# The last 64 columns of w2 as one block of high and low parts, with the search's steps moved along the second product

## The edit

The weights w2 are kept as 320 high columns and 320 low columns beside each other, the low ones with the last 64 first. So columns 256 to 384 hold the high and the low part of the last 64 output columns, and one block with two passes gives high by h in 64 rows and low by h in the other 64. VectorE moves the second half beside the first and adds them; ScalarE and VectorE make the high and low parts in 64 rows, and VectorE copies each to the other 64. This block goes first (q = 0), and the other two follow. The search's counts and spreads come after 10, 12, 12, 9, 9 and 12 matmuls of the second product, in place of 12 each. The gate product takes its blocks in the order 0, 2, 1 in all calls but those of the first product. The loads of w2 are one transfer each instead of two.

```diff
-    W2 = sb("W2", [P, M1, 2, XW], F32R)
+    W2 = sb("W2", [P, M1, 2 * DM], F32R)
...
-        if lo is None:
+        if piece[0] == "w2":
+
+            eng.tensor_tensor(lo[:, :, 0:TAIL], src[:, :, DM - TAIL:], hi[:, :, DM - TAIL:].bitcast(F32), ALU.subtract)
+            lo, src, hi = lo[:, :, TAIL:], src[:, :, 0:DM - TAIL], hi[:, :, 0:DM - TAIL]
+        elif lo is None:
...
-            sp.dma_start(dst[:, :, 0:DM], src).then_inc(inc, 16)
-            sp.dma_start(dst[:, :, DM:XW], src[:, :, DM - TAIL:DM]).then_inc(inc, 16)
+            sp.dma_start(dst, w2_rows[bass.ds(w2_row + a * P, b * P), :].rearrange("(k p) n -> p k n", p=P)).then_inc(inc, 16)
...
-        def x2_part(p, j):
-            dve.wait_ge(x2_hi_ready, 3 * p + j + 1)
-            dve.tensor_tensor(x2_lo[:, j, :], ps[j][:, 0:CAP], x2_hi[:, j, :].bitcast(F32),
-                              ALU.subtract).then_inc(x2_lo_ready, 1)
+        def tail_sum(p):
+
+            dve.wait_ge(f2_done, 3 * p + 1)
+            need(dve, prod_ready, M2 * p)
+            dve.tensor_copy(prod[0:TAIL, 0, :], ps[0][TAIL:P, 0:CAP]).then_inc(tail_moved, 1)
+            dve.wait_ge(tail_moved, p + 1)
+            dve.tensor_tensor(ps[0][0:TAIL, 0:CAP], ps[0][0:TAIL, 0:CAP], prod[0:TAIL, 0, :], ALU.add).then_inc(tail_summed, 1)
+
+        def x2_part(p, q):
+            if q == 0:
+                tail_sum(p)
+            dve.wait_ge(x2_hi_ready, 3 * p + q + 1)
+            if q == 0:
+
+                dve.tensor_copy(x2_hi[TAIL:P, 2, :], x2_hi[0:TAIL, 2, :].bitcast(F32))
+                dve.tensor_tensor(x2_lo[0:TAIL, 2, :], ps[0][0:TAIL, 0:CAP], x2_hi[0:TAIL, 2, :].bitcast(F32),
+                                  ALU.subtract).then_inc(tail_low, 1)
+                dve.wait_ge(tail_low, p + 1)
+                dve.tensor_copy(x2_lo[TAIL:P, 2, :], x2_lo[0:TAIL, 2, :].bitcast(F32)).then_inc(x2_lo_ready, 1)
+            else:
+                dve.tensor_tensor(x2_lo[:, q - 1, :], ps[q][:, 0:CAP], x2_hi[:, q - 1, :].bitcast(F32),
+                                  ALU.subtract).then_inc(x2_lo_ready, 1)
...
-        def x2_part(p, j):
-            act.wait_ge(f2_done, 3 * p + j + 1)
+        def x2_part(p, q):
             need(act, v_done, M2 * p)
-            act.activation(x2_hi[:, j, :], ps[j][:, 0:CAP], ACT.Copy).then_inc(x2_hi_ready, 1)
+            if q == 0:
+                act.wait_ge(tail_summed, p + 1)
+                act.activation(x2_hi[0:TAIL, 2, :], ps[0][0:TAIL, 0:CAP], ACT.Copy).then_inc(x2_hi_ready, 1)
+            else:
+                act.wait_ge(f2_done, 3 * p + q + 1)
+                act.activation(x2_hi[:, q - 1, :], ps[q][:, 0:CAP], ACT.Copy).then_inc(x2_hi_ready, 1)
...
-        def ffn_out(p, j, k0, k1):
-            cols = slice(j * P, (j + 1) * P)
+        def ffn_out(p, q, k0, k1):
+
+            if q == 0:
+                passes = ((slice(2 * P, 3 * P), h_hi), (slice(2 * P, 3 * P), h_lo))
+            else:
+                cols, low = slice((q - 1) * P, q * P), slice(3 * P + (q - 1) * P, 3 * P + q * P)
+                passes = ((cols, h_hi), (cols, h_lo), (low, h_hi))
...
-                   (x2_lo_ready, 3 * p + 3) if f == 0 and g == 0 else None).then_inc((g_done, v_done)[g], 1)
+                   (x2_lo_ready, 3 * p + 3) if f == 0 and g == 0 else None, (0, 2, 1)).then_inc((g_done, v_done)[g], 1)
...
-            for j in range(3):
-                ffn_out(p, j, 0, M1 // 2)
+
+            for middle, whole in ((((0, 0, 5),), ((0, 5, 8), (1, 0, 2))), (((1, 2, 6),), ((1, 6, 8), (2, 0, 1))),
+                                  (((2, 1, 4),), ((2, 4, 8),))):
+                for part in middle:
+                    ffn_out(p, *part)
                 mid(n)
-                ffn_out(p, j, M1 // 2, M1)
+                for part in whole:
+                    ffn_out(p, *part)
                 end(n)
                 n += 1
```

More of the change, by code:

```diff
@@ L596, in experts @@
     Wgv = kept("Wgv", [P, 2, 5, F2], F32R)
-    RAW = 3 * XW
+    RAW = max(3 * DM, F1)
     raw = kept("raw", [P, 2, RAW], F32)
@@ L671, in experts @@
     h_done, h_hi_ready, h_lo_ready = sem("h_done"), sem("h_hi_ready"), sem("h_lo_ready")
+    tail_moved, tail_summed, tail_low = sem("tail_moved"), sem("tail_summed"), sem("tail_low")
     f2_done, x2_hi_ready, x2_lo_ready = sem("f2_done"), sem("x2_hi_ready"), sem("x2_lo_ready")
@@ L686, in n_dmas @@
     def n_dmas(piece):
-        return 2 if piece[0] == "w2" or (piece[0] == "w1" and piece[1] == 2) or (piece[0] == "gv" and piece[2] == 2) else 1
+        return 2 if (piece[0] == "w1" and piece[1] == 2) or (piece[0] == "gv" and piece[2] == 2) else 1
     n_shared, n_expert = len(SHARED_PIECES), len(EXPERT_PIECES)
@@ L721, in piece_views @@
             return W1[:, 2 * a, :], W1[:, 2 * a + 1, :] if a < 2 else None, raw[:, s, 0:F1]
-        src = raw[:, s, 0:b * XW].rearrange("p (k n) -> p k n", k=b)
-        return W2[:, a:a + b, 0, :], W2[:, a:a + b, 1, :], src
+        src = raw[:, s, 0:b * DM].rearrange("p (k n) -> p k n", k=b)
+        return W2[:, a:a + b, 0:DM], W2[:, a:a + b, DM:], src
     def split_hi(act, p, n):
@@ L762, in load @@
         else:
-            dst = raw[:, s, 0:b * XW].rearrange("p (k n) -> p k n", k=b)
-            src = w2_rows[bass.ds(w2_row + a * P, b * P), :].rearrange("(k p) n -> p k n", p=P)
-            sp.dma_start(dst[:, :, 0:DM], src).then_inc(inc, 16)
-            sp.dma_start(dst[:, :, DM:XW], src[:, :, DM - TAIL:DM]).then_inc(inc, 16)
+            dst = raw[:, s, 0:b * DM].rearrange("p (k n) -> p k n", k=b)
+            sp.dma_start(dst, w2_rows[bass.ds(w2_row + a * P, b * P), :].rearrange("(k p) n -> p k n", p=P)).then_inc(inc, 16)
     def sync(sp):
@@ L1238, in turn_x, with blocks @@
             ins.then_inc(xt_done, 1)
[L1240 to L1245, removed]
+        def blocks(out_ap, parts, cols, hi, lo, last_ready=None, order=(0, 1, 2)):
+            passes, waited = [], last_ready is None
+            for a in order:
+                passes += [(4, hi, 2), (4, lo, 2)] if a == 2 else [(2 * a, hi, a), (2 * a, lo, a), (2 * a + 1, hi, a)]
             for k, (w, x, a) in enumerate(passes):
-                if a == 2 and hi is x and last_ready is not None:
+                if a == order[2] and not waited:
                     pe.wait_ge(*last_ready)
+                    waited = True
                 ins = pe.matmul(out_ap, parts(w, cols), x[:, a, :], start=(k == 0), stop=(k == len(passes) - 1))
@@ L1268, in ffn_out @@
             for k in range(k0, k1):
[L1269 to L1273, removed]
+                if k == 0 or k > q + 4:
+                    pe.wait_ge(h_lo_ready, M1 * p + max(k, q + 4) + 1)
+                for n, (cols, x) in enumerate(passes):
+                    ins = pe.matmul(ps[q][:, 0:CAP], W2[:, k, cols], x[:, k, :], start=(k == 0 and n == 0),
+                                    stop=(k == M1 - 1 and n == len(passes) - 1))
             if k1 == M1:
```

## The computation

```python
def _moe_ref(x, w_gate, w1, w2):              # x (3072, 320), w1 (8, 320, 1024), w2 (8, 1024, 320)
    ...
    for e in range(E):
        mask = assigned == e
        h = np.maximum(x[mask] @ w1[e], 0.0)
        out[mask] = h @ w2[e]
    return out.astype(np.float32)

def _moe2_ref(x, w_gate, w_val, w_out):       # (320, 1536), (320, 1536), (1536, 320)
    gate = 1.0 / (1.0 + np.exp(-(x @ w_gate)))
    val = x @ w_val
    return (gate * val @ w_out).astype(np.float32)
```

## The kernel as it stood

| what | value |
|---|---|
| median of 3 runs | 876.18 us |
| the profiled execution's own time | 873.39 us |
| its span | 871.5 us |
| TensorE busy | 809.1 us (93%), 6536 matmuls |
| VectorE busy | 530.0 us (61%) |
| ScalarE busy | 295.9 us (34%) |
| TensorE's share of the chain that ended last | 89% |
| of it the second product (L1272) | 12% |
| mean granted clock | 0.962 of full speed |

### Its profile

One profiled execution on the slowest core, in us unless ns is written; L12 is line 12 of the kernel. 1 busy time (PEld: TensorE's weight loads), 2 busy tenths in 40 slices (PEclk: granted clock), 3 DMA queues, 4 the chain that ended last, 5 costly groups with the idle time before them and its releaser, 6 DMA issues.

```text
span 871.5 us, 17744 instructions
## 1 busy us (share of the span) xinstructions
PE 809.1 (93%) x6536; PEld 778.0 (89%) x6536; DVE 530.0 (61%) x1357; ACT 295.9 (34%) x554; POOL 133.0 (15%) x157
## 2 busy tenths in 40 slices
PE   2999999942699999999999999999999999999994
PEld 2999999941699999999999999999999999999994
DVE  6787878867657655755674576557646652652221
ACT  4455555421313421332243124213421432342221
POOL 4424343332001010101011001101010100101001
PEclk9999999955699999999999999999999999999998
DMA  6778887342302300310140013004101300320000
GB/s 115 144 156 173 172 164 161 76 122 79 117 1 74 100 23 21 108 46 23 48 123 15 8 50 122 23 3 124 45 23 48 118 13 17 102 71 24 1 1 23
DMA packets 135458, 62.63 MB, mean 72 GB/s; under 512 B 115120, under 2 KB 128688, under 8 KB 135408
## 3 DMA queue, kind: packets, MB, share of 16 engines
q1 hardware_dynamic: 132720, 53.31, 25.8%
q0 software_dynamic: 2688, 8.65, 2.7%
HBM read 52.90 MB, written 9.04 MB: 71 GB/s over the span
## 4 chain that ended last, share of the span: by engine, by line
PE 89%; DVE 5%; DMA 1%; issue 1%; ACT 1%; SPq 1%; POOL 1%; ACTq 0%; DVEq 0%; POOLq 0%
PE ps L1249 42%; PE psOut L1295 14%; PE ps L1272 12%; PE psI L473 4%; PE psR L1208 4%; PE psS L462 3%; PE psT L444 2%; PE psJ L479 2%; PE psX L504 2%; PE psE L454 1%; PE psU L489 1%; PE psX L498 1%; PE psR L1237 1%; DMA shared<-x_dram,idx 1%; PE psR L1226 1%
## 5 line engine op out<-in xcount | busy, mean ns | idle before, releaser
L1249 PE MATMUL ps<-x_hi,Wgv 128*128 128x384 f32 x960 | 266.0, 342 | 0.2
L1249 PE MATMUL ps<-x_lo,Wgv 128*128 128x384 f32 x576 | 193.8, 336 | 0.0
L1249 PEld LDWEIGHTS ps<-x_hi,Wgv 128*128 128x128 f32 x960 | 175.2, 188 | 0.9 <-DVE x_lo L966 0.9
L1295 PE MATMUL psOut<-Wo,h_hi 128*128 128x320 f32 x576 | 127.8, 308 | 0.0
L1106 ACT ACTIVATE h_hi<-ps 128x384 fp32r<-128x384 f32 x96 | 47.2, 492 | 185.9 <-DVE ps L973 185.9
L1249 PEld LDWEIGHTS ps<-x_lo,Wgv 128*128 128x128 f32 x576 | 108.3, 188 | 0.0
L1272 PE MATMUL ps<-h_hi,W 128*128 128x384 f32 x384 | 105.1, 344 | 0.0
L1295 PEld LDWEIGHTS psOut<-Wo,h_hi 128*128 128x128 f32 x576 | 99.0, 188 | 0.0
L1249 PE MATMUL ps<-x_hi,W 128*128 128x384 f32 x320 | 90.0, 346 | 0.5 <-DVE x_lo L957 0.5
L1295 PE MATMUL psOut<-Wo,h_lo 128*128 128x320 f32 x288 | 88.9, 309 | 0.0
L973 DVE TENSOR_TENSOR ps<-prod,ps 128x384 f32<-128x384 f32 x96 | 53.8, 561 | 44.9 <-PE ps L1249 42.2
(11 more groups left out here) (187 smaller groups left out, 1235.9 us busy)
## 6 DMA issues: line engine op xcount, KB each, us to landing
raw<-in_moe_w_dram SPq DMA_DIRECT2D x16, 512.0 KB, 4.0
raw<-in_moe_w_dram SPq DMA_DIRECT2D x16, 480.0 KB, 3.6
raw<-in_moe_w_dram SPq DMA_DIRECT2D x16, 256.0 KB, 3.8
q_raw<-in_q_dram SPq DMA_DIRECT2D x24, 160.0 KB, 2.8
k_raw<-in_k_dram SPq DMA_DIRECT2D x24, 160.0 KB, 3.4
v_aug<-in_v_dram SPq DMA_DIRECT2D x24, 160.0 KB, 3.5
o_raw<-in_o_gate_dram SPq DMA_DIRECT2D x24, 160.0 KB, 3.6
x_dram<-x_sb SPq DMA_DIRECT2D x24, 160.0 KB, 2.3
```

What stands on the lines that cost most here:

```text
L1249: ins = pe.matmul(out_ap, parts(w, cols), x[:, a, :], start=(k == 0), stop=(k == len(passes) - 1))
L1295: ins = pe.matmul(psOut[t][:, 0:DM], x[:, PS + s, cols], Wo[:, f, w, :], start=(f == 0 and n == 0), stop=(f == M2 - 1 and n == 2))
```

## A guess before measuring

TensorE was taken to bound the expert stage. From 876.2 us, 11.7 saved on matmuls, 5.7 added by the new wait and 0.4 at the gate product gave 870.6 us, range 867.3 to 873.5.

## Timing with the edit

Run time went down by 0.72%.

The changed kernel takes 869.38 us (median of 8 runs, 866.93 to 872.5), the kernel before 876.04 us (median of 8 runs, 873.36 to 877.9, among them the three of the table above). The ratio is 0.9928, with a 95% interval of 0.9907 to 0.9948: 6.3 us less, 4.6 to 8.1 by the interval.

What follows compares the result with a forecast made beforehand.

Steps and rivals of the forecast that it cites:

- The saving, 8 matmuls per expert on the chain: Second product, expert stage: 8 of 72 matmuls removed per expert, all on the chain, 0.183 us each, 11.7 us saved.
- The new chain on VectorE: Third search step: tail-block copies, add and subtraction take 2.7 to 3.1 us, so levels come about 4.8 us after the count's reading.
- The wait, estimated at 0.95 us in each searching expert: Second product: matmuls don't fully cover the levels; new TensorE wait of 0.95 us in six searching experts, 5.7 us.
- The other search steps should hide: Search steps other than the third: they keep 12 matmuls behind the spread, as before, so should add no wait.
- The wait at the head of the gate product: Gate product's head waits for its last block after 5 matmuls rather than 6, in experts without a search; 0.4 us added.
- Loads and shorter splits of w2 worth nothing: Loading and splitting w2: fewer transfers and shorter splits are off the chain, 0 us.

## Review

### Why the prediction was right, and where its terms were off

The time lay in the range: 869.38 us against 870.6 predicted (867.3 to 873.5), and faster, as forecast. The saving and its main loss were named; the saving was put too high and the loss too low.

**What sets the outcome.** The kernel is faster since TensorE, which bounds the expert stage, does 64 matmuls less, 11.1 us at 0.174 us each. Over 60% of that is lost again, mainly to one wait. VectorE does the new work on the tail block (copy, add, ScalarE's copy, copy, subtraction, copy) after it has read a count of the search and before it makes the levels for the next count. TensorE waits for these levels at that next count, the second of the three within the second product: 1.13 us in each of six searching experts, 6.8 us in all. With VectorE's same work only put in another order, half of it behind the levels, the wait was gone: the second product with its three counts took 13.71 us instead of 14.84, and the kernel 863.8 us.

**The saving, 8 matmuls per expert on the chain, 11.7 us.** Right in kind, 0.6 us too large. 6472 matmuls are left of 6536, all removed ones on the chain. The prediction took 0.183 us each from 12 matmuls in 2.20 us, a stretch that begins just behind a count. Without a search in between, 72 matmuls take 12.50 us and 64 take 11.11 us: 0.174 us each, 1.39 us per expert and 11.1 us in all. The searching experts agree: without the wait their second product with the counts takes 13.71 us, against 15.10 before the change.

**The new chain on VectorE, 2.7 to 3.1 us, and the levels 4.8 us after the count is read.** Right. In the trace it runs from 407.42 to the digit at 410.52, about 3.1 us, and the comparisons end at 412.25, 4.83 us after the reading. Of its copies, the one that reads the matmuls' result in PSUM takes 559 ns, over the estimate of 300 to 450 ns, and those between two SBUF tiles take 354 ns, all for 64 x 384 float32. The Trainium skill, "VectorE: DVE Perf Modes", section "Why PSUM operands drop a tier", says that the mode with two read ports on one tensor needs both SBUF ports, that PSUM has one for VectorE, and that any PSUM operand so caps an fp32 operation at the single rate. These rows agree: a copy of only 8 columns from PSUM takes 154 ns, and if that is taken off both as an estimate of the fixed part, 405 and 200 ns are left, a ratio of 2.0, where the whole times have 1.6.

**The wait, estimated at 0.95 us in each searching expert, 5.7 us.** Mechanism right, size too small: it measured 1.13 us, 6.8 us in all. The prediction let half of the 0.61 us count run ahead of the second half of the levels and took that off, but gave no time to the hand-over. In the trace the levels end at 412.25 us and the count at 412.77; the half count alone is 0.31 us, so about 0.2 us of hand-over was missing, about 1.2 us over six experts. That the wait is fixed work on VectorE less the matmuls that cover it was also shown by the cover: with 24 matmuls between the two counts instead of 21 it was 0.58 us, 0.55 us less, where three matmuls are 0.52 us.

**The other search steps should hide.** Right: the counts before and after the late one take 0.62 and 0.61 us, as before the change. But 16 matmuls around a step were too few, when tried: its count took 0.78 us.

**The wait at the head of the gate product, 0.4 us added in all.** Close: about 0.5 us. The two experts without a search gained about 1.15 us each where the removed matmuls are 1.39, so 0.24 us each is lost there. In the last expert the gate product stood still after 5 matmuls and went on 1.40 us after its start (805.99 to 807.39); before, it went on after 6 matmuls, 1.34 us after its start (810.50 to 811.84). One matmul less ahead of the wait is 0.17 us, and the later end 0.06 us, which together account for the loss.

**Loads and shorter splits of w2 worth nothing.** Right for the loads in the expert stage: with them alone it took 628.93 us from the first second product to the end, against 628.85, and the kernel ran at 0.9996 (0.9975 to 1.0016) of before. The shorter splits, and the new order of the blocks in the gate product, were not run alone; the terms measured here add up to 11.1 - 6.8 - 0.5 = 3.8 us in the expert stage, where the traces have 4.05, so little is left for them.

**The sum.** It forecast 5.6 us less. The mis-sized terms (0.6 us of saving, 1.1 us of wait, 0.1 us at the gate heads) bring that to 3.8, and from the first second product on the two traces differ by 4.05 us. The runs differ by 6.3 us, 4.6 to 8.1. The stretch ahead of it, where the change has only small parts, moves more than the terms do: in five traces it ended between 240.87 and 245.17 us, and at 240.87, 242.40 and 244.79 in three that differ only in the order of the work behind it. The median of the kernel before was itself 876.04 us in 8 runs and 874.35 in 13 later ones. So the closeness of 869.4 to 870.6 is partly luck, and whether something of the change acts in that stretch is open.

### What to carry to other kernels

When a bounding engine runs filler work between two steps of a serial chain on another engine, new work on that other engine is free only up to the slack of that step. Add up the chain from the release to the last operation, with a hand-over (about 0.2 us here), and compare it with the filler: here 5.1 + 0.2 us against 3.9 us of matmuls and the half count of 0.3. If it doesn't fit, cut the new work at a point where the engine waits anyway: the order alone was worth 6.8 us here in the expert stage, where the whole change had brought 4.05. Spreading the search evenly, with 22, 21 and 21 matmuls before the three counts, was not that remedy: with 16, 24 and 24 the stage was 2 us shorter (622.83 us against 624.80). The distances have to follow the length of each step's chain.

Price a removed operation from a stretch where nothing interrupts its kind. Here that was 0.174 us, and 0.183 us next to the counts.

### What the runs showed of the hardware that was not expected

An operation of VectorE on 64 partitions takes as long as on 128: the subtraction from the matmuls' result is 550 ns at 64x384 and 555 ns at 128x384. So moving half a block beside the other costs whole operations. In "Why `tensor_reduce` can't reduce along partition axis" of the page "VectorE: DVE Perf Modes" the Trainium skill says that the data stream along the free dimension, each of the 128 partitions being its own pipeline; the two rows agree. The section also says that there is no path between these pipelines. Here the measurement decides: the copy `prod<-ps` reads partitions 64 to 127 and writes partitions 0 to 63, in one operation of 559 ns.

The groups of the changed kernel's VectorE, columns as in the page's fifth part:

```profile
L988 DVE TENSOR_TENSOR x_lo<-ps,x_hi 128x384 fp32r<-128x384 f32 x16 | 8.9, 555 | 16.6 <-ACT x_hi L1115 16.6
...
L972 DVE COPY prod<-ps 64x384 f32<-64x384 f32 x8 | 4.5, 559 | 3.6 <-PE ps L1303 3.4
...
L983 DVE TENSOR_TENSOR x_lo<-ps,x_hi 64x384 fp32r<-64x384 f32 x8 | 4.4, 550 | 0.1
...
L311 DVE COPY logits<-psX 128x8 f32<-128x8 f32 x23 | 3.5, 154 | 0.0
...
L986 DVE CAST x_lo<-x_lo 64x384 fp32r<-64x384 f32 x8 | 2.8, 354 | 0.3
```

In two executions, one of the kernel before and one with only the loads changed, the expert stage took 628.85 and 628.93 us, while the stage ahead of it ended 2.5 us apart. So a difference of a few microseconds in the expert stage is better read from two traces than from medians.
